# The second layer starts two slots earlier, weight pieces move, and the last tile's tail takes another way

### What does this kernel compute?

```
# attention: B, H, S, D = 4, 8, 576, 64
scores = scale * q @ k^T
scores = where((rel >= 0) & (rel < 128), scores - slopes[h] * |rel|, -1e9)
x = softmax(scores) @ v                     # heads side by side: 2304 x 512
# layer 1: w_in 512 x 2048, w_out 2048 x 512
h = x @ w_in
g = (a0 + a1*h + a2*h^2 + a3*h^3) / (1 + |b0|*|h| + |b1|*h^2 + 1e-6)
y = g @ w_out
# layer 2: w_in 512 x 2048, w_out 2048 x 512
h = y @ w_in2
g = where(h > 0, h, exp(min(h, 0)) - 1)
out = g @ w_out2
```

### Which lines change?

U2 goes from 14 to 12. The weight pieces of slots -1 to 20 are split in slots -3 to 18, and the gram products and the top of the first layer's w_out (TOP_AT, -2 to -4) come earlier. The bound of tile 0, made by VectorE alone in slot -2, is now made as the others are, by GpSimd and VectorE in slots -3 to -1. Y_BOUNCE, Y_FACTORS, Y_HIGH, Y_LOW move from 11, 12, 12, 13 to 10, 11, 11, 11. For the last tile the peak isn't sent to DRAM and back, but spread by one matmul with the identity. The last tile's second half of the output is written to a buffer of its own, and its first half waits only for the first half of the last down step.

```diff
-L1, U2 = 2, 14
+L1, U2 = 2, 12
...
-SPLIT_AT = (-1, -1, -1, -1, -1, 0) + (1, 1, 1, 2, 2) + (3, 3, 4, 5, 5)
-SPLIT_AT += (9, 9, 10, 11, 11, 12, 13, 14, 14, 15, 16, 16) + (17, 18, 19, 20)
+SPLIT_AT = (-3, -2, -2, -1, 0, 0) + (1, 1, 1, 2, 2) + (3, 3, 4, 5, 5)
+SPLIT_AT += (7, 9, 9, 10, 10, 11, 11, 12, 12, 13, 14, 14) + (15, 16, 17, 18)
...
-TOP_AT = (-9, -2, 0, 2, 4, 8)
+TOP_AT = (-9, -4, 0, 2, 4, 8)
...
-MAGNITUDES, FACTORS = -7, -2
-
-BOUND_AT = (4, 5, 6)
-
-Y_COPY, Y_PEAK, Y_BOUNCE, Y_FACTORS, Y_HIGH, Y_LOW = 10, 10, 11, 12, 12, 13
+MAGNITUDES = -7
+
+BOUND_AT = [(-3, -2, -1), (4, 5, 6)]
+
+Y_COPY, Y_PEAK, Y_BOUNCE, Y_FACTORS, Y_HIGH, Y_LOW = 10, 10, 10, 11, 11, 11
...
+        last_out = y_words[:, 0:DM]
...
-                if (s - Y_BOUNCE) % FS == 0 and 0 <= (s - Y_BOUNCE) // FS < TILES:
+                if (s - Y_BOUNCE) % FS == 0 and 0 <= (s - Y_BOUNCE) // FS < TILES - 1:
                     bounce_y((s - Y_BOUNCE) // FS)
...
+            def y_over():
+
+                i = TILES - 1
+                pe.wait_ge(poly, 2 * STEPS)
+                pe.wait_ge(y_peaked, i + 1)
+                pe.matmul(ps_u1[:, 0:P], y_part[:, i % 2:i % 2 + 1].broadcast_to([P, P]), ident,
+                          start=True, stop=True).then_inc(y_spread, 1)
...
                     down2(down_2, 0)
+                    if s == (TILES - 1) * FS + Y_PEAK:
+                        y_over()
                     next_queries()
                     down2(down_2, 1)
...
-            def factors1():
...
             def factors_y(i):
...
-                dve.wait_ge(y_back, 16 * (i + 1))
-                chain(dve.tensor_reduce(y_top[:, one], y_all, op=ALU.max, axis=XY.X))
+                if i < TILES - 1:
+                    dve.wait_ge(y_back, 16 * (i + 1))
+                    chain(dve.tensor_reduce(y_top[:, one], y_all, op=ALU.max, axis=XY.X))
+                else:
+                    dve.wait_ge(y_spread, 1)
+                    chain(dve.tensor_reduce(y_top[:, one], ps_u1[:, 0:P], op=ALU.max, axis=XY.X))
...
-                dve.wait_ge(stored, 16 * (2 * i + (1 if 2 * i < FULL else 2)))
-                dve.tensor_scalar(final[:, :], ps_o[1], out_scale[i % 2], None, ALU.mult).then_inc(out_dve, 1)
+                if i < TILES - 1:
+                    dve.wait_ge(stored, 16 * (2 * i + 1))
+                dve.tensor_scalar(final[:, :] if i < TILES - 1 else last_out, ps_o[1], out_scale[i % 2], None,
+                                  ALU.mult).then_inc(out_dve, 1)
```

More of the change, by code:

```diff
@@ L221, in build @@
         out_scale = [cols(1) for _ in range(2)]
-        tiny, later = cols(8), cols(8)
+        y_bound = cols(1)
+        bounds = [cols(8) for _ in range(2)]
         y_rows = nc.dram_tensor("y_rows", (TILES, P), fp32, kind="Internal").ap()
@@ L282, in build @@
         out_act, out_dve, stored = sem("out_act"), sem("out_dve"), sem("stored")
+        y_spread, half_out = sem("y_spread"), sem("half_out")
         def gram_bank(n):
@@ L435, in store @@
                 else:
+                    src = last_out if g == BLOCKS - 1 else final
                     for half, b in enumerate(batches(g)):
                         at = b * S + QB * P
-                        sp.dma_start(out[at:at + TAIL, :], final[half * TAIL:(half + 1) * TAIL, :]).then_inc(stored, 16)
+                        sp.dma_start(out[at:at + TAIL, :], src[half * TAIL:(half + 1) * TAIL, :]).then_inc(stored, 16)
             load_qk(0)
@@ L459, in _ @@
                     store((s - U2 - FS - 1) // FS, 1)
-                if (s - Y_BOUNCE) % FS == 0 and 0 <= (s - Y_BOUNCE) // FS < TILES:
+                if (s - Y_BOUNCE) % FS == 0 and 0 <= (s - Y_BOUNCE) // FS < TILES - 1:
                     bounce_y((s - Y_BOUNCE) // FS)
+                for n in ((4, 5), (6,), (7,))[s] if 0 <= s < 3 else ():
+                    sp.wait_ge(w_lowed, lows_done(0, n - 4))
+                    load_piece(2, n, raw[2, n])
+                if s == TOP_AT[3]:
+                    sp.wait_ge(gram_made, 4)
+                    for n in range(4):
+                        load_piece(2, n, raw[2, n])
                 for g in range(3, BLOCKS):
@@ L476, in _ @@
                         load_vp(n)
[L477 to L483, removed]
                 if s == TOP_AT[4]:
@@ L510, in normalise, with bound_part @@
                                    ALU.mult).then_inc(probs, 1)
-            def other_tiles(part):
-                hs, turned, line, rest, bound = later[:, 0:2], later[:, 2:4], later[:, 4:5], later[:, 5:6], later[:, 6:7]
+            def bound_part(e, part):
+                values, one = bounds[e], slice(e, e + 1)
+                hs, turned, line, rest, bound = values[:, 0:2], values[:, 2:4], values[:, 4:5], values[:, 5:6], values[:, 6:7]
                 if part == 0:
[L516 to L519, removed]
+                    pool.wait_ge(top_done, 4 if e else 2)
+                    chain(pool.tensor_scalar(values[:, 0:1], v_top[:, one], w_top[:, 0:1], 1e18, ALU.mult, ALU.min))
+                    chain(pool.tensor_tensor(values[:, 1:2], values[:, 0:1], values[:, 0:1], ALU.mult))
@@ L520, in other_tiles @@
                     pool.sem_inc(bound_asked, 1)
-                    pool.tensor_scalar(line, later[:, 0:1], abs_a[:, 3:4], abs_a[:, 2:3], ALU.mult, ALU.add).then_inc(pool_steps, 1)
-                    pool.tensor_scalar(unscale_h[1], w_inv[:, 0:1], x_inv[:, 1:2], None, ALU.mult).then_inc(pool_steps, 1)
-                    chain(pool.tensor_scalar(unscale_y[0], w_inv[:, 1:2], g_inv[:, 0:1], None, ALU.mult), 3)
+                    pool.tensor_scalar(line, values[:, 0:1], abs_a[:, 3:4], abs_a[:, 2:3], ALU.mult,
+                                       ALU.add).then_inc(pool_steps, 1)
@@ L524, in other_tiles @@
+                    chain(pool.tensor_scalar(unscale_h[e], w_inv[:, 0:1], x_inv[:, one], None, ALU.mult), 2)
                 elif part == 1:
-                    pool.wait_ge(bound_told, 1)
+                    pool.wait_ge(bound_told, 3 * e + 1)
                     chain(pool.tensor_tensor(turned, turned, abs_b, ALU.add))
                     pool.sem_inc(bound_asked, 1)
-                    chain(pool.tensor_scalar(b0_scale[1], unscale_h[1], abs_b[:, 0:1], None, ALU.mult))
+                    chain(pool.tensor_scalar(b0_scale[e], unscale_h[e], abs_b[:, 0:1], None, ALU.mult))
@@ L529, in other_tiles @@
                 elif part == 2:
-                    pool.wait_ge(bound_told, 2)
-                    pool.tensor_scalar(rest, turned[:, 0:1], abs_a[:, 1:2], abs_a[:, 0:1], ALU.mult, ALU.add).then_inc(pool_steps, 1)
+                    pool.wait_ge(bound_told, 3 * e + 2)
+                    pool.tensor_scalar(rest, turned[:, 0:1], abs_a[:, 1:2], abs_a[:, 0:1], ALU.mult,
+                                       ALU.add).then_inc(pool_steps, 1)
                     chain(pool.tensor_scalar(line, line, turned[:, 1:2], None, ALU.mult), 2)
@@ L536, in other_tiles, with unscale_down @@
                 else:
[L537 to L540, removed]
+                    pool.wait_ge(bound_told, 3 * e + 3)
+                    pool.tensor_scalar(a_scaled[e], a_c, g_scale[:, one], None, ALU.mult).then_inc(pool_steps, 1)
+                    pool.tensor_scalar(a3_scale[e], unscale_h[e], a_c[:, 3:4], g_scale[:, one], ALU.mult,
                                        ALU.mult).then_inc(pool_steps, 1)
-                    chain(pool.tensor_scalar(a1_scale[1], unscale_h[1], a_c[:, 1:2], g_scale[:, 1:2], ALU.mult, ALU.mult), 4)
+                    chain(pool.tensor_scalar(a1_scale[e], unscale_h[e], a_c[:, 1:2], g_scale[:, one], ALU.mult, ALU.mult), 3)
                     pool.sem_inc(factors, 3)
+            def unscale_down():
+                pool.wait_ge(top_done, 4)
+                for e in range(2):
+                    chain(pool.tensor_scalar(unscale_y[e], w_inv[:, 1:2], g_inv[:, e:e + 1], None, ALU.mult))
+                pool.sem_inc(down_scaled, 1)
             def low1(n):
@@ L551, in _ @@
                     low1(s - 1)
+                for e in range(2):
+                    if s == BOUND_AT[e][0] - 1:
+                        bound_part(e, 0)
+                    for n, at in enumerate(BOUND_AT[e]):
+                        if s == (at if e == 0 else at + 1):
+                            bound_part(e, n + 1)
                 if not scaled_early(s - FIRST):
                     normalise(s - FIRST)
[L554 to L557, removed]
+                if s == BOUND_AT[1][2] + 1:
+                    unscale_down()
         @block.tensor
@@ L627, in qk @@
                     pe.wait_ge(biased, u)
-                if FIRST <= u + FIRST - 1 < LATE:
+                if 0 < u + FIRST <= LATE:
                     pe.wait_ge(top_done, sum(at < u + FIRST for at in TOP_AT))
@@ L711, in up1 @@
                         pe.wait_ge(poly, 2 * (n - 1))
+                    elif n == 1:
+                        pe.wait_ge(top_done, 2)
                     if f == 0:
@@ L799, in down2 @@
```

(70 more changed lines are left out.)

5 lines of the change are left out of this document (3 added, 2 removed).

### What did one profiled run look like?

The page is one execution under the profiler, slowest core; times in us unless marked ns, Lnnn a source line. Parts: engine busy times, 40 slices in busy tenths (PEclk is TensorE's granted clock), DMA queues, the critical chain, the costliest instruction groups (busy, mean ns, idle before and its releaser), DMA issues.

```text
span 982.6 us, 19544 instructions
## 1 busy us (share of the span) xinstructions
PE 929.2 (95%) x7686; PEld 712.0 (72%) x7686; DVE 653.6 (67%) x1403; ACT 601.9 (61%) x1189; POOL 82.6 (8%) x90
## 2 busy tenths in 40 slices
PE   6778988799999999999999999999999999999996
PEld 4566876677777777777777777777777777877563
DVE  4698679888876667666766676666766666663332
ACT  3686678787666666665666666656555655563332
POOL 1212221100000000000000000000000000000000
PEclk9899899899999999999999999999999999999999
DMA  9954431112211110110111101011102000000000
GB/s 267 297 165 139 109 98 33 47 55 65 57 23 33 23 15 22 34 22 15 23 33 23 15 22 34 22 15 25 33 2 36 2 22 1 3 12 12 3 23 21
DMA packets 97179, 46.72 MB, mean 48 GB/s; under 512 B 62337, under 2 KB 93249, under 8 KB 97089
## 3 DMA queue, kind: packets, MB, share of 16 engines
q1 hardware_dynamic: 96800, 45.48, 17.7%
q10 hardware_dynamic: 288, 0.00, 0.0%
HBM read 40.70 MB, written 4.72 MB: 46 GB/s over the span
## 4 chain that ended last, share of the span: by engine, by line
PE 82%; DVE 9%; issue 3%; DMA 3%; ACT 2%; POOL 0%; SPq 0%; DVEq 0%; ACTq 0%
PE psum L699 17%; PE psum L700 17%; PE psum L701 17%; PE psum L795 6%; PE psum L796 6%; PE psum L797 6%; PE psum L684 3%; PE psum L637 3%; PE psum L663 3%; DVE w_lo L1174 2%; PE psum L576 2%; DVE temps L1249 1%; DVE temps L1242 1%; DMA late<-moe_w_in 1%; DMA y_rows<-small 1%
## 5 line engine op out<-in xcount | busy, mean ns | idle before, releaser
L699 PE MATMUL psum<-g,w_hi 128*128 128x256 f16 x576 | 158.6, 275 | 7.6 <-issue 4.9
L699 PE MATMUL psum<-x_hi,w_hi 128*128 128x256 f16 x576 | 158.5, 275 | 3.1 <-DVE x_lo L1158 2.5
L700 PE MATMUL psum<-g,w_hi 128*128 128x256 f16 x576 | 158.5, 275 | 0.0
L701 PE MATMUL psum<-g,w_lo 128*128 128x256 f16 x576 | 158.5, 275 | 0.0
L700 PE MATMUL psum<-x_lo,w_hi 128*128 128x256 f16 x576 | 158.0, 274 | 0.0
L701 PE MATMUL psum<-x_hi,w_lo 128*128 128x256 f16 x576 | 157.9, 274 | 0.0
L699 PE MATMUL psum<-late,w_hi 128*128 128x256 f16 x576 | 157.1, 273 | 0.0
L700 PE MATMUL psum<-late,w_hi 128*128 128x256 f16 x576 | 157.1, 273 | 0.0
L701 PE MATMUL psum<-late,w_lo 128*128 128x256 f16 x576 | 157.0, 273 | 0.0
L947 ACT ACTIVATE temps<-psum,small 128x512 f32<-128x512 f32 x72 | 49.3, 684 | 142.3 <-PE psum L701 142.3
L1137 DVE CUSTOM_DVE_ANT_0 score<-psum,rel 128x256 f32<-128x256 f32 (+1 forms) x134 | 47.6, 393 | 101.5 <-PE psum L637 81.4
(11 more groups left out here) (156 smaller groups left out, 1871.2 us busy)
## 6 DMA issues: line engine op xcount, KB each, us to landing
late<-moe_w_in SPq DMA_DIRECT2D x13, 512.0 KB, 5.1
v_in<-v SPq DMA_DIRECT2D x19, 256.0 KB, 2.9
q_in<-q SPq DMA_DIRECT2D x16, 256.0 KB, 3.1
k_in<-k SPq DMA_DIRECT2D x16, 256.0 KB, 3.7
out<-final SPq DMA_DIRECT2D x16, 256.0 KB, 2.0
late<-moe_w_out SPq DMA_DIRECT2D x7, 512.0 KB, 5.4
w_hi<-moe_w_out SPq DMA_DIRECT2D x6, 512.0 KB, 6.4
w_lo<-moe_w_out SPq DMA_DIRECT2D x6, 512.0 KB, 7.3
```

The costliest lines, as they stand in the source:

```text
L699: pe.matmul(out_ap, ws[0], ms[0], start=first, stop=False, skip_group_check=True)
L700: pe.matmul(out_ap, ws[0], ms[1], start=False, stop=False, skip_group_check=True)
L701: return pe.matmul(out_ap, ws[1], ms[0], start=False, stop=last, skip_group_check=True)
```

### How long did it take before?

| | us |
|---|---|
| median of 3 runs (983.8 to 984.54) | 983.97 |
| the profiled execution's time | 984.44 |
| its span | 982.6 |
| TensorE matmul busy in the span | 929.2 (95%) |
| VectorE busy | 653.6 (67%) |
| ScalarE busy | 601.9 (61%) |

### What was predicted before the run?

TensorE was taken to bound most of the kernel, 929.2 of 982.6 us, so gains come only where it idles. Terms of 2.5, 2.5, 3.5 and 1.5 us sum to 10 us: 974.0 us, range 966 to 981.

### Faster or slower?

Change in run time: -0.46%.

The changed kernel takes 978.67 us (median of 11 runs, 978.14 to 984.58), the kernel before 983.97 us (11 runs, 980.67 to 987.62). The ratio is 0.9954, with a 95% interval of 0.9936 to 0.9972: 4.5 us faster by the ratio, where 10 us were forecast. The same changed kernel was measured again in a later set of runs, and there it took 984.71 us (10 runs) beside 984.94 us for the kernel before, a ratio of 0.9995 (0.9981 to 1.0009). Later sets were taken on two chips, called 14 and 10 here; which chip made the first set isn't on record, so a difference between sets may come from the chip or from the occasion. That difference turns out to be part of the answer.

A forecast was written before the change was run, and what follows sets the result against it.

The forecast's parts named there:

- Two slots of idle time go, 2.5 us: Before the second layer starts: two slots idling TensorE about 2 us each go, up to 4 us, counted as 2.5 us.
- The way to the other side: Round trips of the other eight tiles: VectorE stalls the second layer 3 us a tile, giving 998 us; slower 0.05.
- The last tile's peak by a matmul, 2.5 us: At the last tile: a matmul replaces 12.3 us, two slots of cover (about 10 us) go; 2.5 us gained.
- The last store, 3.5 us: At the very end: with its own buffer VectorE's copy starts at about 974.8, not 978.58; 3.5 us gained.
- The slots before 0, 1.5 us, with no row behind it: Before slot 0: spreading weight splits from slot -1 over -3 to 0 takes 1.5 us from TensorE's idle time.

### Why was the prediction right in direction and wrong in size?

The kernel did get faster in the first set of runs, by 4.5 us where 10 were forecast, and not at all in a later set (984.7 us against 984.9). All engines run one loop over slots, and the second layer is U2 slots behind the first. The main cause of the missing part, and the largest single effect in this change, is that the second layer's earlier start costs time instead of saving it. Put back to its old slot (U2 = 14), together with the later weight pieces and the y slots that hang on it, and with all else as changed, the kernel took 965.9 us, against 978.7 and 984.7 in the two sets of the changed kernel. Most of that cost is the round trip of each tile's peak of y through DRAM, which with the earlier start has a slot less to hide in: with all of these trips taken away the changed kernel went from 984.7 to 971.0 us, 13.7 of the 18.8 us that lie between 984.7 and 965.9. Against the first set it is 7.7 of 12.8 us, a comparison across sets. The other 5 us lie in the slots ahead of tile 0's trip, which the earlier start packs with more weight pieces; that part is read from profiles, and no run shows it alone.

- "Two slots of idle time go, 2.5 us": this step failed. It counted about 2 us of TensorE's idle time a slot (9.8 us from 150 to 200 us) as gained with each slot that goes, and took it that nothing new would bind. But VectorE had had 16.2 us in the kernel before between sending tile 0's peak off and using it, and the changed order gave it 8.7, for a trip that takes 13.2. VectorE stood 4.6 us, ScalarE 8.1, and TensorE 6.3. The fuller slots cost as well: ahead of this wait TensorE stood 4.2 us for attention's output, which VectorE made between two weight splits, and it does so with the trips gone too. The granted clock fell from 2.4 to 1.2 GHz behind this 4.2 us wait, and was 0.71 of full over 150 to 175 us.
- The way to the other side was named, and dismissed for the wrong reason. The prediction saw that eight trips of about 12.3 us would get one slot of some 12 us, and called a stall of 3 us a tile unlikely since VectorE idles a third of a steady slot. Idle share isn't slack at one place: VectorE works in order, and in a steady slot of the first profile it came to the value 10.0 us after it had sent it off (255.25 to 265.26 us for tile 1), not 12. It waited at all eight tiles, 15.2 us in all in the first set and 22.4 in the later one. At tiles 1 to 7 that was 0.9 to 2.4 us each in the first, and 1.5 to 3.7 in the later, where the waits ate the whole gain of the change. So the mechanism named was right, and the 3 us a tile, 24 in all, was more than any profile shows.
- A part that the prediction didn't see at all: the queue that starts the trip waits inside it for the first leg, 7.3 us, and the next raw weight piece is asked for behind it. When VectorE's wait at tile 0 was taken away alone, ScalarE waited 5.7 us for that piece, and the way from slot 11 to 12 was no shorter (19.5 us, against 19.2). With both transfers gone it took 13.7.
- "The last tile's peak by a matmul, 2.5 us": this step failed too. TensorE waited 2.7 us for the last tile's input, as good as the 2.4 us before. The 12.3 us of transfers did go, but so did two slots of cover, and the factor, ready at 917.3 us, lay unused, since ScalarE's order puts its use behind the slot's other work. In the changed kernel's timeline:

```profile
917.14 0.16 DVE L1146 RECIPROCAL small<-small 128x1 f32<-128x1 f32 x1
...
922.16 0.72 ACT L1010 ACTIVATE late<-late,small 128x512 f16<-128x512 f32 x1 [0.76 <-DVE late L1284]
922.79 1.13 ACT L1026 ACTIVATE late<-late,small 128x1024 f16<-128x1024 f32 x1
```

  5.5 us pass between the factor and its use. What was left of the chain was counted as about 6 us. The instructions in it take no more than that, 4.4 us without the matmul, but from the start of the peak (912.57 us) to the end of the last half 12.7 us passed; the place in each engine's program was what counted. With the second layer in slot 14 and the same matmul, TensorE's wait is 0.8 us.
- "The last store, 3.5 us": right. From the last copy's start to the end the time fell from 7.8 to 4.1 us. The buffer of its own, which was given all of it, makes about two thirds (5.3 us with that buffer alone); its kernel was 2.3 us faster than the one before, by the ratio. The rest is the first half's earlier start, as read from the timelines, since no run had it alone.
- "The slots before 0, 1.5 us, with no row behind it": about right as far as it goes. Seven profiles with the changed order start slot 0 at 50.2 to 52.8 us (median 50.8), three with the old order at 51.4 to 54.9 (median 52.6); the pair of the first set is 0.6 us apart. But the larger gain lies behind slot 0 and had no term: the changed kernel is 7.8 us ahead at slot 11. The gain is in slots 2 and 4, which became 4.4 and 4.7 us shorter. TensorE had waited 4.9 us in one before a down product, and 3.3 us in the other for a raw piece from the queue. The loads' new order, run alone, took 3.3 us off the kernel by its ratio. The waits of those slots stood in the trace, and the prediction gave the new order of loads no term. Which of the other moves makes the shorter slot 2 was not tried.

So a sum of four gains came out as 7.8 us of gain up to slot 11 and 3.7 at the very end, near nothing for the last tile, and a loss in place of the term for the earlier start. The loads' new order, which had no term, brought 3.3 us by itself; the whole change brought 4.5 in the first set.

### What carries over to other kernels?

Idle time in a stretch doesn't say that the stretch can be shortened: first list what is in flight across it (a transfer's round trip, the next user of a buffer) and compare each trip's measured length with the time from sending it to the receiver's own place in its program, in the shortest slot. Here trips that outlasted their cover by 0.9 to 2.4 us a tile in one set of runs did so by 1.5 to 3.7 in another, and the kernel took 6.0 us longer. With the second layer and what hangs on it two slots later, no trip was waited for, and the kernel took 965.6 to 966.9 us (four runs of one set). When taking a wait away changes nothing, look in the trace for what else ended at the same moment before you give up the cause.

### What did the runs show that was not expected?

- One value per partition, 512 bytes in all, took 7.2 us to DRAM and 4.8 us back to all partitions (medians of eight) in one profile of the changed kernel, 7.7 and 5.2 in another. The Trainium skill, "DMA: Bandwidth & Descriptors", section "Anatomy of one DMA", gives a fixed part of about 2.0 us for a transfer on GpSimd's path. These were issued by SyncE, and each leg measured two to four times that; for these transfers the measurement decides.
- Granted clock and waits go together here, which makes a wait dearer than its length. In the kernel before, TensorE's clock was 0.78 of full over 72 to 86 us, behind a wait of 4.9 us, and 0.80 over 95 to 112 us, with one of 3.3 us in it, a mix of the two levels of 2.4 and 1.2 GHz. In the changed kernel both stretches have 1.00. Its own wait of 4.2 us took the clock to 1.2 GHz at 161 us, and through the next wait of 6.3 us it stayed there until some 177.5 us. In that time equal matmuls of 256 columns start 0.21 us apart, and 0.11 after it.
- The same program differed by 6.0 us between two sets of runs (978.67 and 984.71), while the kernel before differed by 1.0 (983.97 and 984.94). A change can be 0.5% faster in one set and nothing in the other. The profiles show 7.2 us more of VectorE's waits for the trips, with 0.9 us more in the median trip. Whether the chip or the occasion makes it stays open.
